# The last round's gate and value products as seven block products instead of eight

**Profiler page.** How to read it: one execution, slowest core, us unless ns; L and a number is a source line. 1 busy time by engine, 2 the same in 40 slices (tenths; PEclk the granted TensorE clock), 3 DMA queues, 4 the chain that set the end, 5 groups by cost and what they waited for, 6 DMA issues and landing times.

```text
span 713.3 us, 15043 instructions
## 1 busy us (share of the span) xinstructions
PE 658.7 (92%) x6360; PEld 428.0 (60%) x6372; DVE 370.3 (52%) x658; ACT 300.3 (42%) x517; POOL 411.4 (58%) x269
## 2 busy tenths in 40 slices
PE   3899999999999459999999899999999999999997
PEld 1256756666677449999999874444444444444442
DVE  6778888898874834554456554332232222222321
ACT  1355555655655226766668754131131111221112
POOL 5278768777789489988989965553131111131112
PEclk8699999999999779999999989999999999999999
DMA  6976676586397169686778990000010000010001
GB/s 178 237 190 124 153 196 117 144 200 130 68 311 273 74 184 272 249 285 240 239 272 303 318 350 2 1 0 1 1 43 17 1 0 1 0 60 1 0 1 59
DMA packets 59427, 94.38 MB, mean 132 GB/s; under 512 B 30208, under 2 KB 34432, under 8 KB 58336
## 3 DMA queue, kind: packets, MB, share of 16 engines
q1 hardware_dynamic: 57440, 87.12, 41.9%
q0 software_dynamic: 1920, 6.31, 2.3%
HBM read 76.98 MB, written 6.30 MB: 117 GB/s over the span
## 4 chain that ended last, share of the span: by engine, by line
PE 76%; DVE 11%; DMA 3%; ACT 2%; POOL 2%; issue 2%; another core or an unknown queue 1%; SPq 1%; POOLq 0%; DVEq 0%; ACTq 0%
PE psum L867 9%; PE psum L866 9%; PE psum L865 9%; PE psum L875 4%; PE psum L876 4%; PE psum L877 4%; PE psum L597 3%; PE psum L791 3%; PE psum L793 3%; PE psum L792 3%; PE psum L811 3%; PE psum L813 3%; PE psum L812 3%; PE psum L611 2%; PE psum L612 2%; DVE psum L1162 2%
## 5 line engine op out<-in xcount | busy, mean ns | idle before, releaser
L1541 POOL TENSOR_TENSOR s_lo<-sv,s_hi 128x512 bf16<-128x512 f32 x36 | 41.6, 1156 | 197.3 <-ACT s_hi L920 197.0
L1435 POOL TENSOR_TENSOR probs_lo<-probs 128x768 bf16<-128x768 f32 x80 | 118.9, 1494 | 58.5 <-ACT probs L958 58.2
L1457 POOL TENSOR_TENSOR low<-ring 128x2048 bf16<-128x2048 f32 x39 | 139.2, 3602 | 12.6 <-DMA ring<-in_moe_w 12.5
L958 ACT ACTIVATE probs<-psum 128x384 f32<-128x384 f32 x192 | 92.6, 490 | 74.1 <-PE psum L612 71.5
L867 PE MATMUL psum<-y,low 128*128 128x512 bf16 x288 | 109.2, 379 | 0.0
L866 PE MATMUL psum<-y,ring 128*128 128x512 bf16 x288 | 109.1, 379 | 0.0
L865 PE MATMUL psum<-y,ring 128*128 128x512 bf16 x288 | 109.1, 379 | 0.0
L1392 DVE TENSOR_TENSOR gp<-psum,inv_at 128x512 f32<-128x512 f32 x36 | 24.9, 691 | 150.1 <-PE psum L867 146.3
L1162 DVE TENSOR_REDUCE psum<-psum 128x1 f32<-128x768 f32 x96 | 88.5, 960 | 15.7 <-PE psum L597 15.0
L1078 ACT ACTIVATE sig<-gp 128x512 f32<-128x512 f32 x36 | 22.7, 630 | 138.0 <-DVE gp L1392 138.0
L811 PE MATMUL psum<-hT,ring 128*128 128x0 bf16 x320 | 68.5, 237 | 4.2 <-POOL low L1457 2.0
(11 more groups left out here) (216 smaller groups left out, 1535.4 us busy)
## 6 DMA issues: line engine op xcount, KB each, us to landing
ring<-in_moe_w SPq DMA_DIRECT2D x20, 2048.0 KB, 8.7
pair_in<-in_qk SPq DMA_DIRECT2D x8, 1152.0 KB, 5.7
head<-in_qk SPq DMA_DIRECT2D x16, 384.0 KB
head<-in_qk SPq DMA_DIRECT2D x32, 192.0 KB, 5.5
head<-pair_in SPq DMA_DIRECT2D x32, 192.0 KB, 3.7
value<-in_v SPq DMA_DIRECT2D x16, 192.0 KB, 5.9
ring<-in_moe_w_gate SPq DMA_DIRECT2D x4, 768.0 KB, 10.2
ring<-in_moe_w_val SPq DMA_DIRECT2D x4, 768.0 KB, 11.8
```

Of the source, the lines that this page charges most:

```text
L958: nc.scalar.activation(probs[h % 2][:, t, half * HALF:(half + 1) * HALF], bank(ST_BANK + n % 2)[:, 0:HALF], ACT.Exp, scale=SCALE).then_inc ...
L1435: G.tensor_tensor(probs_lo[par][:, t, :], probs[par][:, t, :], probs_up[par][:, t, :], ALU.subtract)\
L1457: G.tensor_tensor(half_of(lower, k, side), half_of(whole, k, side), half_of(high, k, side), ALU.subtract)\
```

**Timings so far.**

| what | us |
|---|---|
| median of three runs | 709.47 |
| profiled execution, device time | 715.08 |
| its span, first to last instruction | 713.3 |
| TensorE busy | 658.7 (92%) |
| VectorE busy | 370.3 (52%) |
| ScalarE busy | 300.3 (42%) |
| GpSimd busy | 411.4 (58%) |
| mean granted TensorE clock, share of full speed | 0.969 |

**Computes.**

```python
rms = np.sqrt(np.mean(x * x, axis=-1, keepdims=True) + 1e-06)
xn = x / rms * rms_g
g = xn @ w_gate                      # 1536 x 512 @ 512 x 1536
silu = g * (1.0 / (1.0 + np.exp(-g)))
val = xn @ w_val                     # 1536 x 512 @ 512 x 1536
return (silu * val @ w_out)          # @ 1536 x 512
```

**Modification.** Steps 24 to 35, the last round, form gate and value differently. The 512 tokens are taken as two halves of 256, the inner dimension as two halves of 256, and gate and value as the two halves of the output. That is a product of two-by-two blocks, done with seven block products and sums instead of eight (Winograd's form of Strassen's method). `seven_blocks(n)` replaces `gate_and_value(n)`: seven products, each of two inner blocks and three matmuls of 128x128 weights by 256 tokens, 42 matmuls in banks 0 to 3 of every step.

- Operands. Four blocks of the weights per `f` and the cross block are sums or differences, formed in steps 13 to 24, one `f` a step: VectorE adds in the new buffer `mix` (`mix_weights`), ScalarE writes the high parts (`weights_high`), GpSimd the low parts (`weights_low`) over weights that the second round has used for the last time. Sums of the tokens' blocks are formed in steps 6, 8, 10 and 12 in four parts (`mix_columns`, `columns_high`, `columns_low`), into `y`'s spare columns and over the last round's own ones. They include the tokens' norm, so the gate isn't multiplied by it in the last round and the output rows are copied without it.
- Results. ScalarE copies three blocks out of PSUM (`copy_blocks`), VectorE adds or subtracts the others in five operations (`join_blocks`).
- In all rounds ScalarE applies Silu itself instead of Sigmoid, and VectorE's multiplication L1394 is gone; `gp` and `sv` become the halves of one buffer.
- `project(22)` comes ahead of `seven_blocks(24)` instead of behind step 24's products. At the end tile 2 of steps 33 and 34 moves ahead of the wait for step 35's low part.
- The fourth output buffer is one of its own and no longer part of `ring`.

The diff, cut to its core, with eight spaces of indentation and blank lines removed:

```diff
+LAST = ROUNDS - 1
+FIRST = LAST * KF2
+WEIGHT_AT = [FIRST - KF2 + 1 + f for f in range(KF2)]
+COLUMN_AT = [6, 8, 10, 12]
...
+mix = sb("mix", [P, 5 * 2 * P], F32, at)
...
-gp = [sb(f"gp{i}", [P, GROUP], F32, at) for i in range(2)]
-sig = [sb(f"sig{i}", [P, GROUP], F32, at) for i in range(2)]
+gv = [sb(f"gv{i}", [P, 2, GROUP], F32, at) for i in range(2)]
+gp, sv = [x[:, 0, :] for x in gv], [x[:, 1, :] for x in gv]
 silu = [sb(f"silu{i}", [P, GROUP], F32, at) for i in range(2)]
-sv = [sb(f"sv{i}", [P, GROUP], F32, at) for i in range(2)]
+o_sb += [sb("o_sb3", [P, DM], F32, at)]
...
+    def block(o, jj, high, low_part, c, operand, first, last):
+        x_hi, x_lo = (columns_of(c, jj, part)[:, operand // 2, operand % 2, :] for part in range(2))
+        mm(o, high, x_hi, start=first, stop=False)
+        mm(o, high, x_lo, start=False, stop=False)
+        return mm(o, low_part, x_hi, start=False, stop=last)
...
+    def mixed(o, c, f, unit, operand):
+        for jj in range(2):
+            cols = slice(jj * P, (jj + 1) * P)
+            last = block(o, jj, mixed_high(f)[:, unit, cols], mixed_low(f)[:, unit, cols], c, operand, jj == 0, jj == 1)
+        return last
...
+    def seven_blocks(n):
+        c, f, m = n // KF2, n % KF2, n - FIRST
+        pe.wait_ge(mix_low, job_of_weights(f) + 1)
+        if f == 0:
+            pe.wait_ge(mix_low, job_of_columns(3) + 1)
+        left, right = slice(0, SUB), slice(SUB, GROUP)
+        if m:
+            pe.wait_ge(blocks_copied, COPIES * (m - 1) + 1)
+        else:
+            pe.wait_ge(sv_ready, FIRST - 1)
+        crossed(bank(0)[:, left], c, f, B_CROSS).then_inc(blocks_ready, 1)
+        if m:
+            pe.wait_ge(blocks_copied, COPIES * (m - 1) + 2)
+            pe.wait_ge(blocks_taken, TAKES * (m - 1) + 1)
+        plain(bank(1)[:, left], c, f, 1, B_STEP)
+        mixed(bank(1)[:, right], c, f, C_STEP, B_UPPER).then_inc(blocks_ready, 1)
+        if m:
+            pe.wait_ge(blocks_copied, COPIES * m)
+            pe.wait_ge(blocks_taken, TAKES * (m - 1) + 3)
+        else:
+            pe.wait_ge(sv_ready, FIRST)
+        mixed(bank(2)[:, left], c, f, C_OWN, B_OTHER)
+        mixed(bank(2)[:, right], c, f, C_VALUE, B_OWN).then_inc(blocks_ready, 1)
+        if m:
+            pe.wait_ge(blocks_taken, TAKES * m)
+        mixed(bank(3)[:, left], c, f, C_BACK, B_LOWER)
+        plain(bank(3)[:, right], c, f, 0, B_BACK).then_inc(blocks_ready, 1)
...
     spread(2)
-    for n in range(2, STEPS):
+    for n in range(2, FIRST):
         gate_and_value(n)
+        project(n - 2)
+    project(FIRST - 2)
+    seven_blocks(FIRST)
+    for n in range(FIRST + 1, STEPS):
+        seven_blocks(n)
         if n < STEPS - 1:
             project(n - 2)
...
+    for n in (STEPS - 3, STEPS - 2):
+        project_tile(n, 2)
     pe.wait_ge(slo_ready, STEPS)
     for t in range(2):
         project_tile(STEPS - 1, t)
-    for t in range(2, GT):
-        for n in (STEPS - 3, STEPS - 2, STEPS - 1):
-            project_tile(n, t)
+    project_tile(STEPS - 1, 2)
+    for n in (STEPS - 3, STEPS - 2, STEPS - 1):
+        project_tile(n, 3)
...
+    def copy_blocks(n):
+        m, four = n - FIRST, four_of(n)
+        act.wait_ge(slo_ready, n - 1)
+        act.wait_ge(blocks_ready, READY * m + 1)
+        copy(four[:, 1:3, :], bank(0)[:, 0:SUB].unsqueeze(1).broadcast_to([P, 2, SUB])).then_inc(blocks_copied, 1)
+        act.wait_ge(blocks_ready, READY * m + 2)
+        copy(four[:, 3, :], bank(1)[:, 0:SUB]).then_inc(blocks_copied, 1)
+        act.wait_ge(blocks_ready, READY * m + 3)
+        copy(four[:, 0, :], bank(2)[:, 0:SUB]).then_inc(blocks_copied, 1)
...
+    def weights_high(f):
+        act.wait_ge(mix_ready, job_of_weights(f) + 1)
+        act.wait_ge(gv_ready, FIRST - KF2 + f + 1)
+        copy(mixed_high(f), mix[:, 0:8 * P].rearrange("p (r c) -> p r c", r=4))
+        copy(cross(f, 0), mix[:, 8 * P:10 * P].rearrange("p (r c) -> p r c", r=2)).then_inc(mix_high, 1)
...
+    def columns_high(i):
+        c, jj, q = LAST, i // 2, i % 2
+        act.wait_ge(mix_ready, job_of_columns(i) + 1)
+        copy(columns_of(c, jj, 0)[:, :, :, q * QUARTER:(q + 1) * QUARTER],
+             mix[:, QUARTER:9 * QUARTER].rearrange("p (m h c) -> p m h c", m=4, h=2)).then_inc(mix_high, 1)
...
     for n in range(STEPS):
-        act.wait_ge(gp_ready, n + 1)
+        if n < FIRST:
+            act.wait_ge(gp_ready, n + 1)
+        else:
+            copy_blocks(n)
+            act.wait_ge(blocks_taken, TAKES * (n - FIRST + 1))
         if n >= 2:
-            act.wait_ge(silu_ready, n - 1)
-        nc.scalar.activation(sig[n % 2][:, :], gp[n % 2][:, :], ACT.Sigmoid).then_inc(sig_ready, 1)
+            act.wait_ge(sv_ready, n - 1)
+        nc.scalar.activation(silu[n % 2][:, :], gp[n % 2], ACT.Silu).then_inc(silu_ready, 1)
...
             act.wait_ge(projected, GT * (n - 2))
-        copy(s_hi[n % 3][:, :], sv[n % 2][:, :]).then_inc(shi_ready, 1)
...
         if n in SPLIT_AT:
             scale_group(SPLIT_AT.index(n) + 2)
+        if n in WEIGHT_AT:
+            weights_high(WEIGHT_AT.index(n))
+        if n in COLUMN_AT:
+            columns_high(COLUMN_AT.index(n))
         if n % KF2 == 1 and n > KF2:
             for t in range(GT):
...
+    def mix_weights(f):
+        g, cols = f // GF, slice((f % GF) * P, (f % GF + 1) * P)
+        if job_of_weights(f):
+            dve.wait_ge(mix_low, job_of_weights(f))
+        dve.wait_ge(w_scaled, KD * (g + 1))
+        w = group_of(ring[g])[:, :, :, cols]
+        V.tensor_tensor(mix[:, 0:4 * P].rearrange("p (a j c) -> p a j c", a=2, j=2), w[:, :, 0:2, :], w[:, :, 2:4, :], ALU.add)
+        V.tensor_tensor(mix[:, 4 * P:8 * P].rearrange("p (j c) -> p j c", j=KD), w[:, 1, :, :], w[:, 0, :, :], ALU.subtract)
+        V.tensor_tensor(mix[:, 8 * P:10 * P].rearrange("p (j c) -> p j c", j=2), w[:, 0, 0:2, :], w[:, 1, 2:4, :], ALU.add)\
+            .then_inc(mix_ready, 1)
...
+    def mix_columns(i):
+        c, jj, q = LAST, i // 2, i % 2
+        dve.wait_ge(mix_low, job_of_columns(i))
+        dve.wait_ge(inv_ready, ROUNDS)
...
+        norm = inv_at[:, c, :].rearrange("p (h c) -> p h c", h=2)[:, :, q * QUARTER:(q + 1) * QUARTER]
+        own.link(V.tensor_tensor(four, part(0), part(1), ALU.add))
+        own.link(V.tensor_tensor(four, four, norm.unsqueeze(1).broadcast_to([P, 2, 2, QUARTER]), ALU.mult))
+        pair = mix[:, 7 * QUARTER:9 * QUARTER].rearrange("p (k c) -> p k c", k=2)
+        V.tensor_tensor(mix[:, 4 * QUARTER:5 * QUARTER], mix[:, QUARTER:2 * QUARTER], mix[:, 2 * QUARTER:3 * QUARTER], ALU.add)
+        V.tensor_tensor(mix[:, 5 * QUARTER:7 * QUARTER], mix[:, 2 * QUARTER:4 * QUARTER], mix[:, 0:2 * QUARTER], ALU.subtract)
+        V.tensor_tensor(pair, four[:, :, 0, :], four[:, :, 1, :], ALU.add).then_inc(mix_ready, 1)
...
+    def join_blocks(n):
+        m = n - FIRST
+        four = gv[n % 2][:, :, :].rearrange("p a (h c) -> p (a h) c", h=2)
+        middle = four[:, 1:3, :].rearrange("p m c -> p (m c)")
+        dve.wait_ge(blocks_ready, READY * m + 2)
+        dve.wait_ge(blocks_copied, COPIES * m + 2)
+        V.tensor_tensor(middle, middle, bank(1), ALU.add).then_inc(blocks_taken, 1)
+        dve.wait_ge(blocks_ready, READY * m + 3)
+        dve.wait_ge(blocks_copied, COPIES * m + 3)
+        V.tensor_tensor(four[:, 3, :], four[:, 3, :], bank(2)[:, SUB:GROUP], ALU.add).then_inc(blocks_taken, 1)
+        dve.wait_ge(blocks_taken, TAKES * m + 1)
+        V.tensor_tensor(middle, middle, bank(2), ALU.subtract).then_inc(blocks_taken, 1)
+        dve.wait_ge(blocks_ready, READY * m + 4)
+        V.tensor_tensor(four[:, 0, :], four[:, 0, :], bank(3)[:, SUB:GROUP], ALU.subtract).then_inc(blocks_taken, 1)
+        dve.wait_ge(blocks_taken, TAKES * m + 3)
+        V.tensor_tensor(middle, middle, bank(3), ALU.subtract).then_inc(blocks_taken, 1)
+        dve.wait_ge(silu_ready, n + 1)
+        V.tensor_tensor(sv[n % 2], sv[n % 2], silu[n % 2][:, :], ALU.mult).then_inc(sv_ready, 1)
+    for n in range(STEPS):
+        if n < FIRST:
+            gate_and_value(n)
+        else:
+            join_blocks(n)
+        if n in WEIGHT_AT:
+            mix_weights(WEIGHT_AT.index(n))
+        if n in COLUMN_AT:
+            mix_columns(COLUMN_AT.index(n))
...
+    def weights_low(f):
+        pool.wait_ge(mix_high, job_of_weights(f) + 1)
+        if f == 0:
+            pool.wait_ge(spread_ready, ROUNDS)
+        G.tensor_tensor(mixed_low(f), mix[:, 0:8 * P].rearrange("p (r c) -> p r c", r=4), mixed_high(f), ALU.subtract)
+        G.tensor_tensor(cross(f, 1), mix[:, 8 * P:10 * P].rearrange("p (r c) -> p r c", r=2), cross(f, 0), ALU.subtract)\
+            .then_inc(mix_low, 1)
...
```

More of the change, by code:

```diff
@@ L57 @@
 OUT_AHEAD = 2
+LAST = ROUNDS - 1
+FIRST = LAST * KF2
+WEIGHT_AT = [FIRST - KF2 + 1 + f for f in range(KF2)]
+COLUMN_AT = [6, 8, 10, 12]
+SUB = GROUP // 2
+QUARTER = GROUP // 4
+C_OWN, C_VALUE, C_STEP, C_BACK, C_CROSS = range(5)
```

(67 more changed lines are left out.)

26 lines of the change are left out of this document (20 added, 6 removed).

**Outcome.** The kernel now needs 0.59% less time.

The changed kernel takes 703.91 us (median of ten runs, 701.94 to 708.12), the kernel before 709.13 us (ten runs, 705.34 to 712.03); the ratio is 0.9941, 95% interval 0.9922 to 0.9960, so 2.8 to 5.5 us less; the ratio itself stands for 4.2 us, the two medians are 5.2 apart. Forecast were 703.5 us and 6.0 us less.

A forecast was written before the change was run, and what follows sets the result against it. TensorE's matmul stream was taken as the bound: -7.1 us from products plus 1.1 us of tail gave -6.0 us, 709.1 us for the profiled execution; carrying over its 5.6 us above the median gave 703.5 us. Range 701 to 706, 8 in 10 700.5 to 708.

The forecast's parts named there:

- The bound: Dense layer: TensorE's matmul stream sets the time, other engines three quarters idle; columns taken from TensorE are paid in full.
- The price of 256 columns: Last round's products: 0.1090 us per matmul, 42 take 4.58 us; a step saves 0.59 us, twelve save 7.1 us.
- Waits that are met cost nothing: TensorE's up to four waits per step in `seven_blocks`: zero cost if met, upper end 4.8 us.
- Are the waits met?: Last round's bank hand-overs: over 4 us of slack each, row copies at n = 25 included; cost zero.
- no wait of TensorE on `blocks_taken`: Sign in the timeline: TensorE never waits for VectorE's joining operations that take blocks from the banks.
- Forming the sums: Steps 6 to 24: a 6.1 us chain per weights job against a 7.84 us step, hidden by TensorE's products; cost zero.
- thinner cover: Weights jobs: if two of three additions wait out a GpSimd operation, the chain is 8.5 us, twelve jobs 8 us late.
- The tail: After the last products: low part later, four stores 1.29 us apart; 1.1 us longer, bounds 0.5 and 2.0.
- The clock: Rival: TensorE's clock falls in the 0.95 us tail gap, halving speed for 18 matmuls; 706.9 us, chance 0.06.
- Loads exposed at waits: Rival: weight loads not pulled ahead over TensorE's waits, four places in 12 steps; +4.8 us, 708.3 us, chance 0.08.
- no table load: Against the rival that Silu and Copy share no ScalarE table, loads showing in the tail: +2.6, 706.1 us, chance 0.04.
- The sum: Whole kernel: -7.1 + 1.1 = -6.0 us, ends -7.3 and -3.8, giving 703.5 us; chance 0.74.

The follow-up runs named there:

- the eighth block: Changed kernel with the cross product formed a second time into bank 0's unused half, read by nobody; median 709.48 us, ratio 1.0021 to the kernel before.
- the even order: Changed kernel with project(22) behind seven_blocks(24) again, nothing else; dense layer 284.15 us, median 702.39 us, ratio 0.9908 to the kernel before.
- a gap of 1.83 us: Changed kernel with tile 2 of steps 33 and 34 behind the wait for step 35's low part again; median 704.07 us, ratio 0.9953.

**Why the prediction was right, point by point.**

- *The bound.* Right. TensorE's stream: the eighth block cost its 7 us in full, and forming the sums beside it nothing (164.80 of 164.80 us).
- *The price of 256 columns.* Right: 0.1090 us from the line, 0.109 measured. The saving of 7.1 us before deductions is what the even order shows: T at 269.91 us behind the first product against 277.05, 7.14.
- *Waits that are met cost nothing.* Right: 42 products with up to four waits among them take 4.58 us, 42 x 0.109.
- *Are the waits met?* This step failed, by 0.96 us. It took every step to be 7.25 us, each with its projection, and put "Cost zero" to n = 25. The change list had `project(22)` ahead of step 24; so steps 24 and 25 have no projection between them, and the 2.67 us of that projection are missing from the slack of 4 us that was worked out for an even row. The weights job of step 24 and the row copies of step 25 were priced each on its own against that slack, not behind one another on ScalarE's queue. By the prediction's own 4 us neither the missing 2.67 us nor the 3.1 us for which the job holds ScalarE would have been enough by itself; together they are. Of these two only the order was undone by itself. One of the prediction's own signs, no wait of TensorE on `blocks_taken`, failed with it, once, in step 26.
- *Forming the sums.* Right in its result. In its parts, VectorE's third addition took more than the 0.43 us it was priced at: it took 1.38 us in 11 of 12 jobs (below). That is one of the three additions, where the prediction's thinner cover had allowed for two, and the lead of 11 steps swallowed it.
- *The tail.* 1.1 us forecast, 0.75 measured. The low part came at T + 4.66, not 4.95: back-to-back operations of VectorE overlap by 0.08 us each (the fifth starts at 688.65, the fourth at 688.32 lasts 0.41), which the sum of durations left out, so that the fifth ended at T + 1.32 and not at T + 1.63. The stores went by their queue as foretold, T + 6.41 and three times 1.27.
- *The rivals.* The clock stayed, also with a gap of 1.83 us. Silu takes 0.63 us, and no table load comes behind the one of L1171 at 419.72 us. Loads exposed at waits would have cost up to 4.8 us; 42 products at 0.109 us leave nothing for them.
- *The sum.* -6.0 was forecast, and -7.14 + 0.96 + 0.75 = -5.43 came: 0.96 us that was put at nothing, partly made up by a tail priced 0.35 too high. That 703.91 us is so near to the 703.5 forecast is luck beyond this, as a median scatters by 1 to 2 us. The mechanism stands on the traces and not on this nearness.

**What to carry to other kernels.**

In this kernel one engine was busy in every microsecond at full clock. Work taken from it was paid in full (7.14 of 7.1 us), and work given to its idle neighbours was free where it was early by whole steps; at the end, where nothing stood between it and the next need, it cost 0.75 us. Price the new instruction by a line through two widths of the same kind. Slack worked out for the steady row holds for the steady row: go through the first step, the last one and each step with extra work by itself, in each engine's queue order, and look for two heavy steps that the new order puts side by side. Where whole times scatter by more than the question, measure the stretch between two fixed instructions in the trace.

**What was not expected of the hardware.**

VectorE's third addition of a weights job, two SBUF operands of 256 columns, took 1.30 us on the mean where the form of that size with a PSUM operand took 0.42, and `s_lo` on GpSimd 1.31 on the mean over all steps where it had been 1.16. In 11 of 12 jobs the addition meets `s_lo`: it takes 1.38 us, and `s_lo` 1.47 or more. In the one job where GpSimd was issuing stores and `s_lo` came 2.9 us later, the same addition took 0.42 us and `s_lo` 1.16. Both pay for the meeting. Groups of the changed kernel by form:

```profile
L1554 DVE TENSOR_TENSOR mix<-ring 128x256 f32<-128x256 f32 x12 | 15.6, 1300 | 0.0
L1604 DVE TENSOR_TENSOR gv<-gv,psum 128x256 f32<-128x256 f32 x12 | 5.0, 414 | 0.0
```

Two jobs from the timeline, the one without a meeting first:

```profile
531.53 0.42 DVE L1554 TENSOR_TENSOR mix<-ring 128x256 f32<-128x256 f32 x1
534.41 1.16 POOL L1777 TENSOR_TENSOR s_lo<-gv,s_hi 128x512 bf16<-128x512 f32 x1
...
613.42 1.48 POOL L1777 TENSOR_TENSOR s_lo<-gv,s_hi 128x512 bf16<-128x512 f32 x1 [5.66 <-ACT s_hi L1038]
613.80 1.38 DVE L1554 TENSOR_TENSOR mix<-ring 128x256 f32<-128x256 f32 x1
```

The 1.83 us gap at the end left the clock at 1.00, the 1.96 us gap of the earlier trace rows had it at 0.50 behind; the two places differ in more than the 0.13 us: ahead of the second one TensorE was busy in only 1.19 of 2.00 us (404 to 406 us), ahead of the first in 6.00 of 6.00 (680 to 686 us). Which of this mattered was not taken apart.
